# The second MLP layer of the second pass as seven products of halves, in seven PSUM banks

## The diff under test

From slot 37 on, the second layer of a slot's 256 hidden features is seven products of halves too, of 6 matmuls of 256 columns each, and each product adds up over a block's 4 slots in a bank of its own (0 to 3 and 5 to 7). The first layer's four rounds of a slot now all use bank 4. VectorE makes the sums of the hidden features that the products read (r22, s3, s1, s2, s4), and hid7 holds seven high and seven low parts. The sums of the second layer's weights, with their high and low parts, are made in pass 0, written to memory and read back around slot 36. At a block's end three banks are copied by ScalarE and eight additions on VectorE put the quadrants of the output together; GpSimd adds u and the partial result to each other and then to the four quadrants. In pass 1, three or four of the seven items of u have only one buffer, and their loads wait for the round of the last slot that reads them. Pass 0 keeps its own form of the second layer.

```diff
--- before.py
+++ after.py
...
+Q_ORDER = [A11_, A22_, S3_, S1_, S2_, A12_, S4_]
+Q_BANK = {A11_: 6, A22_: 7, S3_: 5, S1_: 0, S2_: 1, A12_: 2, S4_: 3}
...
+DRAINS = ["h21", "h22", "u2", "o11", "w12", "o12", "o21", "o22"]
...
+        q = [("q", (k - 1, e)) for e in Q_ORDER] if k > HALF else [(x, k - 1) for x in "abcd"]
...
+        if k == HALF:
+            return [x for pair in zip(r, q) for x in pair]
+        return [r[0], q[0], q[1], r[1], q[2], q[3], r[2], q[4], q[5], r[3], q[6]]
...
+    if k > HALF:
+        steps += [("hs3", k - 1), ("hs", k - 1), ("h21", k - 1), ("hs4", k - 1)]
...
+    if HALF <= k < UNITS:
+        return (steps + [("e1", k)] + extra[1] + [("e2", k), ("h11", k)] + extra[2] + [("e3", k), ("hcc", k)] + extra[3] + [("e4", k)]
+                + extra[4])
...
+        elif k <= UNITS:
+            steps = [("c21", k - 1), ("s4", k - 1), ("lcc", k - 1), ("ls3", k - 1), ("ls", k - 1), ("l21", k - 1), ("ls4", k - 1)]
+        else:
+            return []
+        if k == UNITS:
+            return steps + drains(*DRAINS)
+        steps += drains("u2", "o11") if s == 1 else drains("o21", "o22") if s == 2 else []
+        steps += [("uu", k), ("l11", k)]
+        steps += drains("h21", "h22") if s == 0 else drains("w12", "o12") if s == 1 else []
+        return steps + [("cc", k), ("r22", k), ("s3", k), ("s1", k), ("s2", k)]
...
-            def load_items(b):
-                sp.wait_ge(round_done, 16 * (b - 1))
-                for e in range(ITEMS):
-                    sp.wait_ge(item_stored[e], 16 * NB)
-                    sp.dma_start(item(b, e).bitcast(F32), items_d[b - NB, e]).then_inc(item_landed[b % 2][e // 2], 16)
+            def load_item(b, e):
+                sp.wait_ge(item_stored[e], 16 * NB)
+                sp.dma_start(item(b, e).bitcast(F32), items_d[b - NB, e]).then_inc(item_landed[b % 2][e // 2], 16)
+
+            def load_single(b, e):
+
+                if b > NB:
+                    sp.wait_ge(round_done, 16 * b - 4 + {T1: 2, T3: 3, B22: 3, T4: 4}[e])
+                load_item(b, e)
...
+            load_item(NB, T4)
+            load_c2w(1)
+            sp.wait_ge(ch2_done, 4 * HALF)
+            load_c2w(2)
+            load_c2w(3)
+            for e in (B11, T2, B21):
+                load_item(NB + 1, e)
             for b in range(NB, 2 * NB):
+                n = b - NB
+                if b + 1 < 2 * NB:
+                    for e in (T1, T3, B22, T4):
+                        load_single(b + 1, e)
+                if b + 2 < 2 * NB:
+                    for e in (B11, T2, B21):
...
+            def add_part(n, j):
+                pool.wait_ge(xs_landed[j], 32 * (n + 1))
+                nc.gpsimd.tensor_tensor(xs[:, j], xs[:, j], part(j), ALU.add).then_inc(part_added, 1)
+
+            def fold(n, t, d):
+                if (t, d) == (1, 0):
+                    pool.wait_ge(drained_1, 8 * n + DRAINS.index("h21") + 1)
+                elif (t, d) == (1, 1):
+                    pool.wait_ge(drained_1, 8 * n + DRAINS.index("h22") + 1)
+                elif (t, d) == (0, 1):
+                    pool.wait_ge(copied, 3 * n + 3)
+                else:
+                    pool.wait_ge(drained_1, 8 * n + DRAINS.index("o11") + 1)
+                pool.wait_ge(part_added, 4 * (n + 1))
+                o = quadrant(o_sb, t, d)
+                nc.gpsimd.tensor_tensor(o, o, quadrant(xs, t, d), ALU.add).then_inc(folded, 1)
+
+            def combine_w(u):
+                w = c2s_raw[:, 1]
+                pool.wait_ge(w_landed, W_BASE + 64 * (u + 1))
+                nc.gpsimd.tensor_tensor(w[:, T1_], w[:, T3_], w[:, R11_], ALU.subtract).then_inc(w_added, 1)
+                pool.wait_ge(w_added, 4 * u + 1)
+                nc.gpsimd.tensor_tensor(w[:, T2_], w[:, R22_], w[:, T1_], ALU.subtract).then_inc(w_added, 1)
+                nc.gpsimd.tensor_tensor(w[:, T3_], w[:, T3_], w[:, R22_], ALU.subtract).then_inc(w_added, 1)
+                pool.wait_ge(w_added, 4 * u + 2)
+                nc.gpsimd.tensor_tensor(w[:, T4_], w[:, R21_], w[:, T2_], ALU.subtract).then_inc(w_added, 1)
...
+            def low_w(u):
+                pool.wait_ge(c2_rounded, 4 + u + 1)
+                for j in range(ITEMS):
+                    last = nc.gpsimd.tensor_tensor(c2s[:, 1, j], c2s_raw[:, 1, j], c2s[:, 0, j], ALU.subtract)
+                last.then_inc(c2_ready, 1)
...
+            def w_item(u):
...
+                for js in (slice(0, 4), slice(4, ITEMS)):
+                    last = nc.scalar.copy(c2s[:, 0, js], c2s_raw[:, 1, js])
+                last.then_inc(c2_rounded, 1)
...
+            def drain_1(n, what):
+                if what == "p1":
+                    act.wait_ge(q_done, 28 * n + 21 + Q_ORDER.index(A11_) + 1)
...
+                    nc.scalar.copy(g_sb[:], ps[:, Q_BANK[A11_]]).then_inc(copied, 1)
...
+                    nc.scalar.copy(quadrant(o_sb, 0, 1), bank(S1_)).then_inc(copied, 1)
...
+                if step == "h11":
...
+                    nc.scalar.copy(hid7[:, 0, A11_], prods[:, 2]).then_inc(h11_done, 1)
+                elif step == "hcc":
...
+                    nc.scalar.copy(hid7[:, 0, A22_], prods[:, 4]).then_inc(hcc_done, 1)
+                elif step == "hs3":
...
+                    nc.scalar.copy(hid7[:, 0, S3_], s3_sb[:]).then_inc(hs_done, 1)
+                elif step == "hs":
...
+                    nc.scalar.copy(hid7[:, 0, S2_:S1_ + 1], s2_s1()).then_inc(hs_done, 1)
+                elif step == "h21":
...
+                    nc.scalar.activation(hid7[:, 0, A12_], prods[:, 6], ACT.Relu).then_inc(h21_done, 1)
+                elif step == "hs4":
...
+                    nc.scalar.copy(hid7[:, 0, S4_], prods[:, 7]).then_inc(hs_done, 1)
+                elif step == "e1":
...
+                    nc.scalar.copy(prods[:, 0:2], ps[:, 4].rearrange("p (e n) -> p e n", e=2)).then_inc(evicted, 1)
+                elif step == "e2":
...
+                    nc.scalar.copy(prods[:, 3], ps[:, 4, NW:2 * NW])
...
+                elif step == "e3":
...
+                    nc.scalar.copy(prods[:, 4:6], ps[:, 4].rearrange("p (e n) -> p e n", e=2)).then_inc(evicted, 1)
+                else:
+                    act.wait_ge(round_done, 4 * a + 4)
+                    act.wait_ge(l21_done, a)
+                    nc.scalar.copy(prods[:, 6], ps[:, 4, 0:NW]).then_inc(evicted, 1)
...
+                if what == "h21":
+                    dve.wait_ge(copied, 3 * n + 2)
...
+                    o, x, y = quadrant(o_sb, 1, 0), bank(A22_), halves(u2_sb)
+                elif what == "h22":
+                    dve.wait_ge(copied, 3 * n + 3)
+                    o, x, y = quadrant(o_sb, 1, 1), bank(S1_), halves(u2_sb)
+                elif what == "u2":
+                    dve.wait_ge(q_done, q + Q_ORDER.index(S2_) + 1)
...
+                    o, x, y = halves(u2_sb), bank(S2_), halves(g_sb)
+                elif what == "o11":
+                    dve.wait_ge(q_done, q + Q_ORDER.index(A12_) + 1)
...
+                    o, x, y = quadrant(o_sb, 0, 0), bank(A12_), halves(g_sb)
+                elif what == "w12":
+                    dve.wait_ge(folded, 4 * n + 3)
...
+                    o, x, y = quadrant(o_sb, 0, 1), quadrant(o_sb, 0, 1), halves(u2_sb)
+                elif what == "o12":
+                    dve.wait_ge(q_done, q + Q_ORDER.index(S4_) + 1)
...
+                    o, x, y = quadrant(o_sb, 0, 1), bank(S4_), quadrant(o_sb, 0, 1)
+                else:
+                    d = ("o21", "o22").index(what)
+                    dve.wait_ge(folded, 4 * n + 1 + d)
+                    dve.wait_ge(drained_1, 8 * n + DRAINS.index("u2") + 1)
+                    o, x, y = quadrant(o_sb, 1, d), quadrant(o_sb, 1, d), halves(u2_sb)
+                nc.vector.tensor_tensor(o, x, y, ALU.add).then_inc(drained_1, 1)
...
+            def late_step(step, a):
...
+                elif step == "r22":
...
+                    nc.vector.tensor_scalar_max(p[:, 4], p[:, 4], 0.0).then_inc(made, 1)
+                elif step == "s3":
...
+                    nc.vector.scalar_tensor_tensor(out=s3_sb[:], in0=p[:, 5], scalar=0.0, in1=p[:, 2], op0=ALU.max,
+                                                   op1=ALU.subtract).then_inc(made, 1)
+                elif step == "s1":
...
+                    nc.vector.scalar_tensor_tensor(out=p[:, 5], in0=p[:, 5], scalar=0.0, in1=p[:, 4], op0=ALU.max,
+                                                   op1=ALU.add).then_inc(made, 1)
+                elif step == "s2":
...
+                    nc.vector.tensor_tensor(p[:, 3], p[:, 5], p[:, 2], ALU.subtract).then_inc(made, 1)
+                elif step == "s4":
...
+                    nc.vector.scalar_tensor_tensor(out=p[:, 7], in0=p[:, 6], scalar=0.0, in1=p[:, 3], op0=ALU.max,
+                                                   op1=ALU.subtract).then_inc(s4_done, 1)
+                elif step == "lcc":
...
```

(143 more changed lines are left out.)

231 lines of the change are left out of this document (175 added, 56 removed).

## What the kernel has to compute

```python
def _moe2_ref(x, U, V, w_ch1, w_ch2) -> np.ndarray:
    xt = x.transpose(0, 2, 1)
    h = xt @ U @ V
    u = x + h.transpose(0, 2, 1)
    ch = np.maximum(u @ w_ch1, 0.0) @ w_ch2
    return (u + ch).astype(np.float32)
```

## Baseline

| | before |
|---|---|
| median of 3 runs | 1286.8 us |
| profiled execution, its own time | 1286.72 us |
| profiled execution, span | 1285.0 us |
| PE busy | 1267.7 us (99%) |
| VectorE (DVE) busy | 731.7 us (57%) |
| ScalarE (ACT) busy | 585.0 us (46%) |
| GpSimd (POOL) busy | 253.3 us (20%) |
| chain that ended last | PE 95%; DVE 1%; DMA 1%; ACT 1% |

### Its profile

How to read it: one execution, slowest core, us unless ns; L and a number is a source line. 1 busy time by engine, 2 the same in 40 slices (tenths; PEclk the granted TensorE clock), 3 DMA queues, 4 the chain that set the end, 5 groups by cost and what they waited for, 6 DMA issues and landing times.

```text
span 1285.0 us, 25107 instructions
## 1 busy us (share of the span) xinstructions
PE 1267.7 (99%) x9583; PEld 1137.0 (88%) x9583; DVE 731.7 (57%) x1269; ACT 585.0 (46%) x1227; POOL 253.3 (20%) x333
## 2 busy tenths in 40 slices
PE   6999999999999999999999999999999999999998
PEld 5899889889988998899898899999999999999997
DVE  7868547844864567866656655444643344334434
ACT  4545534643563436645544544444533333333332
POOL 5403111210311256300000000007711011101110
PEclk9999999999999999999999999999999999999999
DMA  9233403421240348567666756545642455235521
GB/s 319 74 99 90 142 1 91 115 92 42 80 131 10 101 145 313 193 219 237 227 215 224 242 179 208 197 180 194 233 169 87 171 213 195 84 149 213 211 90 45
DMA packets 128269, 199.80 MB, mean 155 GB/s; under 512 B 49120, under 2 KB 72032, under 8 KB 127904
## 3 DMA queue, kind: packets, MB, share of 16 engines
q1 hardware_dynamic: 117360, 162.88, 37.7%
q0 software_dynamic: 10800, 35.40, 7.6%
HBM read 120.11 MB, written 78.12 MB: 154 GB/s over the span
## 4 chain that ended last, share of the span: by engine, by line
PE 95%; DVE 1%; DMA 1%; ACT 1%; SPq 1%; issue 1%; DVEq 0%; ACTq 0%
PE ps L1366 21%; PE ps L1367 20%; PE ps L1368 20%; PE ps L1568 9%; PE ps L1567 9%; PE ps L1566 9%; PE ps L1383 2%; PE ps L1410 1%; DMA qk_in<-in_qkv 1%; PE ps L1476 1%; PE ps L1477 1%; PE ps L1521 1%; PE ps L1522 1%; PE ps L1545 0%; SPq L560 0%
## 5 line engine op out<-in xcount | busy, mean ns | idle before, releaser
L1568 PE MATMUL ps<-u_items,c1w 128*128 128x256 f32 x848 | 240.0, 283 | 0.0
L1567 PE MATMUL ps<-u_items,c1w 128*128 128x256 f32 x848 | 239.8, 283 | 0.0
L1566 PE MATMUL ps<-u_items,c1w 128*128 128x256 f32 x848 | 239.1, 282 | 0.2 <-DVE u_items L1284 0.2
L1366 PE MATMUL ps<-c,hid 128*128 128x512 f32 x576 | 227.7, 395 | 0.0
L1367 PE MATMUL ps<-c,hid 128*128 128x512 f32 x576 | 227.3, 395 | 0.0
L1368 PE MATMUL ps<-c,hid 128*128 128x512 f32 x576 | 224.2, 389 | 0.0
L1292 DVE TENSOR_TENSOR prods<-prods 128x512 f32<-128x512 f32 x72 | 51.2, 711 | 258.8 <-ACT prods L1081 258.8
L1566 PEld LDWEIGHTS ps<-u_items,c1w 128*128 128x128 f32 x848 | 161.7, 191 | 11.4 <-DVE u_items L1284 0.8
L1567 PEld LDWEIGHTS ps<-u_items,c1w 128*128 128x128 f32 x848 | 161.7, 191 | 9.5
L1568 PEld LDWEIGHTS ps<-u_items,c1w 128*128 128x128 f32 x848 | 161.7, 191 | 0.0
L1368 PEld LDWEIGHTS ps<-c,hid 128*128 128x128 f32 x576 | 108.3, 188 | 24.8
(11 more groups left out here) (152 smaller groups left out, 2796.1 us busy)
## 6 DMA issues: line engine op xcount, KB each, us to landing
items_d<-u_items SPq DMA_DIRECT2D x63, 512.0 KB, 3.4
u_items<-items_d SPq DMA_DIRECT2D x43, 512.0 KB, 8.9
qk_in<-in_qkv SPq DMA_DIRECT2D x36, 512.0 KB, 3.8
late_items<-items_d SPq DMA_DIRECT2D x20, 512.0 KB, 12.2
zx_raw<-x SPq DMA_DIRECT2D x36, 256.0 KB, 3.2
xu<-x SPq DMA_DIRECT2D x36, 256.0 KB, 3.6
u_d<-xu SPq DMA_DIRECT2D x36, 256.0 KB, 3.6
part_d<-o_sb POOLq DMA_DIRECT2D x36, 256.0 KB, 3.3
```

The source lines that it names most:

```text
L1366: nc.tensor.matmul(outs, lh, rh, start=first, stop=False)
L1566: nc.tensor.matmul(o, hi, u[:, 0, c], start=first and c == 0, stop=False, skip_group_check=True)
L1567: nc.tensor.matmul(o, hi, u[:, 1, c], start=False, stop=False, skip_group_check=True)
L1568: last = nc.tensor.matmul(o, lo, u[:, 0, c], start=False, stop=stop and c == 1, skip_group_check=True)
```

## Timing with the edit

Change in run time: +2.7%.

The changed kernel took 1322.4 us (median of 4 runs, 1320.14 to 1323.77) against 1287.0 us: 1.0274 times as long, 95% interval 1.0256 to 1.0291. It is 35 us slower.

The account below looks back on a forecast made before the run. TensorE alone was taken to set pass 1's time. From 1286.8 us, 19.5 saved, plus 3 for the slots, 1 for loads around slot 36 and 6 at the end, gave 1277.3 us; range 1270 to 1290.

Parts of the forecast that it names:

- Two layers' matmuls: Second layer, slots 37 to 71: 42 short matmuls (5.01 us) replace 24 long (5.57 us), saving 0.56 us per slot, 19.5 us.
- VectorE beneath TensorE: Pass 1 slots: VectorE's 8.1 of 10.0 us nearly fits beneath TensorE; 0.05 to 0.1 us lost per slot, 3 us.
- The rival that was named: Every slot's bank 4 eviction loop closes late: 0.7 us per slot instead of 0.1, 1298 us; chance of slower 0.14.
- The rival's other branch: Single-buffered items landing late close the bank 4 loop late; same 0.7 us per slot, 1298 us, within slower's 0.14.
- The end: After the last slot's products, copies, eight additions of 0.69 us and GpSimd's additions follow each other: about 6 us more.
- Pass 0 and the change of pass: Loads around slot 36 were counted at 1 us; no other cost was counted for pass 0.

## Afterwards

### Why the prediction was wrong

I forecast 1277 us (1270 to 1290) with a chance of 0.78 of a faster kernel; it took 1322.4 us and is 35 us slower. The main cause: the change gives GpSimd eight additions of 512 elements per block while VectorE makes the operands that TensorE waits for. An instruction of VectorE that runs beside one mostly lasts 1.3 to 2.0 us in place of 0.3 to 0.7. With these additions cut to one column the kernel took 1284.6 us, and with the same additions made by VectorE itself 1289.2 us. In the traces, moving them to VectorE gave back 24.9 us in slots 40 to 71, 2.9 us in slots 36 to 40 and 2.0 us at the end, some 30 of the 35 us.

- **Two layers' matmuls.** The saving was put at 0.56 us per slot (24 long matmuls for 42 short ones). Right in kind and nearly in size: once GpSimd's additions no longer hold VectorE up a slot takes 10.07 us against 10.56, so 0.49 us.
- **VectorE beneath TensorE.** This is the step that failed. It was argued that 8.1 us of VectorE's work nearly fits into a slot of 10.0 us, with 0.05 to 0.1 us lost per slot. The sum took each instruction at its length in the kernel before, 0.42 and 0.69 us, where GpSimd made no addition beside it. In the changed kernel means of 0.70 us (256 elements) and 1.08 us (512) came out, and a block took 43.45 us where 40.3 were possible: 0.79 us lost per slot. The load itself was no obstacle: with GpSimd's additions cut to one column VectorE was busy for 7.1 us of each slot of 10.07, and with eight whole additions more on it for 228.8 of 280 us, and TensorE in both for 280.00. Nor was the drain: cut to one column, with GpSimd's additions whole, it left the kernel at 1321.4 us.
- **The rival that was named.** The way to a slower kernel was described as a loop that closes late with VectorE slowed by GpSimd, at 0.7 us per slot and 1298 us: round 3, its eviction, VectorE's sum cc and its maximum r22, ScalarE's high part hcc, r4's eviction, r1. That was the mechanism at one of the two places where TensorE waited (r1 behind r4's eviction, 9.3 us in 950 to 1310 us); the other, the low part lcc held up behind VectorE's sum c21 (7.3 us), was not named. The price per slot was near the 0.79 us measured, which is partly luck, since nothing was worked out for it; a slower kernel was weighed too low, at 0.14. The rival's other branch, single-buffered items that land late, never showed: no wait of TensorE in 950 to 1310 us ends with a transfer. From slot 40 to slot 71 the kernel lost 9.8 us where a gain of about 15 was counted, some 25 of the 45 us of error. Most of the rest lies in pass 0 and slots 36 to 40 (some 7 us each) and at the end (3 us), so 1298 us was too low as well.
- **Why so little contention costs so much.** All four rounds share bank 4, so r1 waits for the eviction of r4 with one product of 0.72 us between, and the low part lcc is needed 2.2 us into the slot (18 matmuls of 0.12 us). The kernel before with eight such additions on GpSimd stretched VectorE's instructions too (904 ns for 512 elements) and took only 4 us more, since VectorE was busy for under half of the time there (146 of 310 us). The loss needs both: the contention and a VectorE on TensorE's path. The kernel before has a second bank for the rounds as well, and what that was worth was not tried by itself.
- **The end.** 6 us more were counted, 9.2 us came. Four additions of GpSimd take 4.96 us in a row, from 1.2 us before the last matmul starts (at 1305.33 us), and the last sums of VectorE wait for the third of them and then run beside the fourth; with those additions on VectorE the part after slot 71 was 2.0 us shorter (25.1 us):

```profile
1304.16 4.96 POOL L976 TENSOR_TENSOR o_sb<-o_sb,xs 128x512 f32<-128x512 f32 x4 [17.75 <-DVE o_sb L1575]
...
1307.93 1.74 DVE L1575 TENSOR_TENSOR o_sb<-o_sb,u_sb 128x512 f32<-128x512 f32 x1 [1.71 <-POOL o_sb L976]
```

- **Pass 0 and the change of pass.** One microsecond was counted; slots 0 to 36 took 7.1 us more and slots 36 to 40 6.0 us more. The first figure varies: in three kernels that differ from the changed one only in pass 1, slots 0 to 36 took 1.2 to 5.4 us more than before. In pass 0, loads of u's blocks stood behind the weights' store and load in SyncE's order, and one slot took 17.7 us. In slots 36 to 40 GpSimd's additions account for 2.9 us, as with them on VectorE they took 43.6 us in place of 46.5. What makes the other 3.1 us was not tried, and what the later loads of the weights give stays open: without the other move they gave 4 us, of which some may be the stall's own variation, and with the additions on VectorE as well the intervals overlap (1287.8 against 1289.2 us).

The contention can be read off the timeline: one of VectorE's additions of 256 elements, 0.42 us alone, ran from 1104.67 to 1106.58 us around a GpSimd addition from 1104.98 to 1106.28 us, longer than both lengths added. The Trainium skill, on the page "SBUF — State Buffer", section "Who interferes with whom", says that VectorE and GpSimd share one pair of SBUF ports as an exclusive lock: "A DVE instruction with two SBUF inputs contends with a GpSimd instruction that reads SBUF". By that rule, the trace agrees: the drain additions with one operand in PSUM kept their length, though 7 of the 14 shown ran for 0.52 us of their 0.68 beside a GpSimd addition, while many of those with two operands in SBUF did not (up to 1.79 us), as two groups of VectorE in 960 to 1300 us of the changed kernel show:

```profile
L1575 DVE TENSOR_TENSOR o_sb<-o_sb,u_sb 128x512 f32<-128x512 f32 x24 | 24.5, 1046 | 0.0
...
L1575 DVE TENSOR_TENSOR o_sb<-ps,u_sb 128x512 f32<-128x512 f32 x14 | 9.0, 682 | 0.0
```

The sentence quoted doesn't cover VectorE's maximum, which has one operand in SBUF and a constant and was held up all the same, 1.27 us in place of 0.29. The same section says that TensorE and ScalarE never wait on anyone. For ScalarE the trace agrees: its instructions kept their lengths beside GpSimd's additions (hcc, SBUF to SBUF, 0.41 us in both cases). For TensorE the kernel before with eight additions on GpSimd agrees, where it stayed busy for 309.06 of 310 us.

### What to carry to other kernels

Before work is given to an idle GpSimd, ask whether VectorE is on the critical path at that time: if it is, count each GpSimd addition as time taken from VectorE, and compare it with making the addition on VectorE. By an estimate from the busy times per block, each of GpSimd's eight additions cost VectorE 1.0 us of busy time (35.9 us with them whole, 28.2 us with them cut to one column), and each cost 0.6 us where VectorE made it itself (32.9 us). Durations read from a profile hold only for the neighbours that they had there. A saving in matmul columns of 5% per slot is soon eaten by the end of the kernel and the change of pass, so price these two by their own chains before the change is made.

### What the runs showed of the hardware

- In 960 to 1240 us of the changed kernel, an instruction of VectorE with two SBUF operands that was held up by a GpSimd addition took some 0.9 to 1.1 us more (256 elements: mostly 1.49 to 1.52 us in place of 0.42; 512 elements: L1636 1.59 us on average in place of 0.69), and at worst 1.5 to 1.6 us more (the sum c21 1.91 us, and once another, L1607, 1.99 us). The maximum of one SBUF operand and a constant was held up too: 1.27 in place of 0.29 us.
- The hold-up goes both ways. Of GpSimd's 68 additions in 950 to 1310 us 36 took 1.26 to 1.33 us, but 21 took 1.72 to 1.81 us. One of these began at 1090.99 us, 0.15 us after VectorE's L1586; that one took 0.74 us in place of 0.69, and GpSimd's took 1.75 us.
- Giving VectorE eight more additions per block left its busy time lower than with GpSimd making them (228.8 against 231.3 us of 280, and per block 32.9 against 35.9): busy time in the page includes the time for which an instruction is held up.
- In the second half of the stall in pass 0 of the changed kernel, and for 5 us beyond it, the granted clock had a mean of 0.66, so a part of these 10 us ran at 1.2 and not 2.4 GHz; from 855 us on it was 1.00 again. Before it fell TensorE had been busy for 3.52 of 5 us. In 850 to 855 us TensorE started 22 matmuls where it starts 33 in the kernel before. TensorE's busy time and clock around it (us; busy PE, PEld, DVE, ACT, POOL, each with its instructions; clock, DMA share, GB/s):

```profile
835.00:840.00 5.00, 5.00 (x35) 4.61 (x34) 1.12 (x2) 1.22 (x2) 0.00 (x0) 1.00 0.59 204
840.00:845.00 5.00, 3.52 (x22) 2.79 (x20) 0.00 (x0) 0.00 (x0) 2.77 (x4) 1.00 0.39 134
845.00:850.00 5.00, 2.12 (x8) 2.02 (x9) 3.03 (x5) 2.73 (x7) 0.06 (x1) 0.66 0.07 19
850.00:855.00 5.00, 5.00 (x22) 4.34 (x22) 4.26 (x7) 3.41 (x6) 3.01 (x4) 0.66 0.26 105
```
